# Key-value products of two heads: alternating heads at every step instead of one head after the other

## The chip, the cores and the metric

The kernel runs on one core of a Trainium2 chip. The metric is device time in microseconds (us), median of several executions. The trace and the page come from one profiled execution of the kernel before the change.

## The reference

Three stages follow one another: a linear attention, a gated feed-forward layer over all tokens, and a mixture of experts in which each token goes to one expert.

```python
q_s = softmax(q, over head_dim);  k_s = softmax(k, over the sequence)
kv  = einsum('bhsd,bhse->bhde', k_s, v)        # one 64 x 64 matrix per head
x   = einsum('bhsd,bhde->bhse', q_s, kv)       # 4 batches x 8 heads x 576 x 64 -> 2304 tokens x 512
x   = (sigmoid(x @ w_gate) * (x @ w_val)) @ w_out        # d_ff = 1536
out[i] = gate(i) * relu(x[i] @ w1[e]) @ w2[e],  e = argmax(x[i] @ w_route)   # 8 experts, 1024 wide
```

The change touches the line `kv` alone. All data are 32-bit floats.

## The kernel before, in words

**Attention.** The 8 heads of a batch are taken in 4 pairs (p = 0 to 3). The 576 positions of a head lie as 96 partitions times J = 6 steps. Each pair goes through stages named by letters, and each engine has its own share of a stage: *pre* (VectorE takes maxima of keys, L709, and of queries, L712; GpSimd subtracts those of the queries, L421), *A* and *B* (TensorE turns the key maxima, L968 and L972; VectorE subtracts them, L719), *E* and *K* (ScalarE exponentials of queries, L541, and keys, L544), *Q* (VectorE sums of the queries, L738 to L742, GpSimd division, L424), *C* (the product of keys and values), *D0* and *D1* (TensorE turns the queries, L987; ScalarE copies them out, L549), and *X* (queries times the 64 x 64 matrices, L994; ScalarE and VectorE split the result into a high and a low part, L554 and L733).

**Stage C** is the one that changes. For head h2 = 0, 1 of the pair and step j = 0 to 5, a matmul at L979 has 96 x 64 exponentials of keys as its stationary side and 96 x 65 values as its moving side. The 65th column holds ones and so gives the sum that divides. Head 0 accumulates into partitions 0 to 63 of a PSUM bank, head 1 into partitions 64 to 127 of the same bank. Each of these 12 matmuls appears in the trace as two weight loads and two matmul instructions, so a stage C is 24 loads and 24 matmuls. The last matmul alone increments `kv_summed`. VectorE waits for it (L723), and then divides into `kv_bd` (L725, L729). SyncE waits for it before it refills key and value buffers (L310 and L326).

**Schedule.** For batch 0 all stages run ahead of everything else in the order of the list FIRST_ATTENTION, which has C of pairs 0, 1, 2, 3 in it; VectorE also makes low parts of first weights there (L748, `wg_lo`), after ScalarE has made the high ones (L559, `wg_hi`). For batches 1 to 3 the stages are put as fillers between the matmuls of the feed-forward layer: a loop runs three times, and each pass has an odd tile (288 tokens) and an even tile. The table ATTENTION gives each stage a place (f, m) in the odd tile: C of the four pairs is at (4,1), (5,1), (9,1) and (10,1), that is, between the output matmuls of column block f and the value matmuls of f. So there are 4 products C ahead of the loop and 12 in it.

**The feed-forward tile.** For each of 12 blocks f: 12 gate matmuls into `gate_ps` (L947 to L949), 12 output matmuls of an earlier block into `acc_ps` (L1019 to L1021), 12 value matmuls into `val_ps` (L947 to L949). Beside them, ScalarE does the exponential (L573), VectorE one addition, one reciprocal and the product with the values (L754, L756, L760), ScalarE and GpSimd the high and low parts (L582, L431). VectorE takes up its own part of the attention stages at the same places in its own order.

**After the loop** come the last tile, the routing, and the experts (matmuls L1138 to L1140), which have no stage C.

Of the kernel before, what the change touches and what calls it, by code (L numbers as in the profile page):

```python
# [19 lines left out]
def linear_attention_moe_moe(nc, q, k, v, w_gate, w_val, w_out, w_route, w1, w2, out, capacity):  # L20
# [12 lines left out]
    J = S // G  # L33
# [19 lines left out]
    with ExitStack() as ctx:  # L53
# [214 lines left out]
        def k_of(p, first):  # L268

            if first and p >= 2:  # L270
                part = 2 * J * DH * (p - 2)
                return shared[0:G, part:part + 2 * J * DH].rearrange("g (h j d) -> g h j d", h=2, j=J)
            return k_buf[:, p % 2]

        def q_of(p, first):

            if first and p >= 2:
                part = 2 * J * DH * p
                return shared[0:G, part:part + 2 * J * DH].rearrange("g (j h d) -> g j h d", h=2, j=J)
            return q_buf[:, p % 2]  # L280

        def bank_of(kind, first, p):

            if not first:
                return misc_ps if kind in ("A", "D0") else attn_ps
            even = {"A": misc_ps, "B": gate_ps, "C": val_ps, "D0": acc_ps[0], "D1": acc_ps[1], "X": attn_ps}
            odd = {"A": misc_ps, "B": gate_ps, "C": attn_ps, "D0": acc_ps[2], "D1": acc_ps[3], "X": misc_ps}
            return (odd if p % 2 else even).get(kind)
# [651 lines left out]
        def _(pe):  # L940
# [16 lines left out]
            def take(bank, semaphore, count):  # L957
                if bank.name in last_read:
                    pe.wait_ge(*last_read[bank.name])
                last_read[bank.name] = (semaphore, count)  # L960

            def attend(b, h, kind, p, first=False):
                n, s = PAIRS * b + p, p % 2
                bank = bank_of(kind, first, p)
                if kind == "A":
                    take(bank, k_maxed, n + 1)
                    pe.wait_ge(k_parted, n + 1)
                    pe.transpose(bank[:, 0:G], k_part[:, s, :], ident[0:G, 0:G]).then_inc(k_max_turned, 1)  # L968
                if kind == "B":
                    take(bank, k_shifted, n + 1)  # L970
                    pe.wait_ge(k_maxed, n + 1)
                    pe.transpose(bank[0:G, 0:P], k_max[:, s:s + 1].to_broadcast([P, G]), ident[:, :]).then_inc(k_max_spread, 1)  # L972
                if kind == "C":
                    take(bank, kv_ready, 2 * n + 2)
                    pe.wait_ge(k_exped, n + 1)
                    pe.wait_ge(v_loaded[s], 64 * b + 32 * (p // 2) + 32)
                    for h2 in range(2):
                        for j in range(J):
                            mm = pe.matmul(bank[DH * h2:DH * (h2 + 1), 0:DH + 1], k_of(p, first)[:, h2, j, :], v_buf[:, s, h2, j, :],  # L979
                                           start=j == 0, stop=j == J - 1)  # L980
                    mm.then_inc(kv_summed, 1)
                if kind in ("D0", "D1"):
                    m, js = int(kind[1]), J // 2
                    take(bank, qT_ready, 2 * n + m + 1)
                    pe.wait_ge(q_normed, n + 1)
                    for j in range(js):
                        mm = pe.transpose(bank[:, G * j:G * (j + 1)], q_of(p, first)[:, js * m + j].rearrange("g h d -> g (h d)"), ident[0:G, 0:G])  # L987
                    mm.then_inc(q_turned, 1)
                if kind == "X":

                    take(bank, x_lo_set, KC * (2 * b + h) + p + 1)
                    pe.wait_ge(qT_ready, 2 * n + 2)
                    pe.wait_ge(kv_ready, 2 * n + 2)
                    pe.matmul(bank[:, 0:HALF], kv_bd[:, p, :], q_T[:, p, HALF * h:HALF * (h + 1)],  # L994
                              start=True, stop=True).then_inc(x_summed, 1)
# [79 lines left out]
            for kind, p in FIRST_ATTENTION:  # L1075
                attend(0, 0, kind, p, True)

            tile(0, lambda f, m: [attend(0, 1, kind, p) for kind, p in EVEN_X.get((f, m), [])], before=False)
            pe.wait_ge(wo_lo_set, FC // 2)
            pe.wait_ge(wr_loaded, 16)  # L1080
            with pe.Fori(0, B - 1) as i:
                last_read.clear()

                def odd(f, m):
                    for kind, p in ATTENTION.get((f, m), []):
                        attend(i + 1, 0, kind, p)
                    for kind, g in ODD_ROWS.get((f, m), []):
                        rows(i, 0, kind, g)

                def even(f, m):  # L1090
                    for kind, p in EVEN_X.get((f, m), []):
                        attend(i + 1, 1, kind, p)
                    for kind, g in EVEN_ROWS.get((f, m), []):
                        rows(i, 1, kind, g)
                parity[0] = 1
                tile(2 * i + 1, odd)
                parity[0] = 0
                tile(2 * i + 2, even)
# [103 lines left out]
```

## Time and profile before

| | us |
|---|---|
| median of 3 runs | 833.96 (832.7 to 834.91) |
| profiled execution, span from first to last instruction | 832.1 |
| TensorE matmul busy in that span | 778.8 (94%) |
| VectorE / ScalarE / GpSimd busy | 500.0 / 261.9 / 232.6 |

The profiled execution's own time is shown only as its span; the runs' times include what lies around it. Busy time of TensorE counts matmuls in flight, so overlapping ones count once. A timeline row gives start, length, engine, line, operation and the count of merged instructions. The length runs to the end of the last of them, and matmul ends are modelled.

### The profile page before, as it was taken

What the parts mean: (1) busy time and instruction counts of PE and PEld (TensorE: products, weight loads), DVE (VectorE), ACT (ScalarE), POOL (GpSimd) and SP (SyncE); (2) the same over time, 40 slices, a digit from 0 to 9 for tenths busy, and PEclk for the clock granted to TensorE, in tenths of its full rate; (3) what the DMA queues carried; (4) which work ended last, traced back from release to release, by engine and by line L of the source; (5) the groups of instructions that cost most, each with busy time, mean ns of one, the idle gap of its engine ahead of it and who ended that gap; (6) DMA issues with size and microseconds to landing.
All of it is one profiled execution on the core that took longest, in us unless ns stands there. A gap on an engine that the chain in (4) does not pass through costs nothing.

```text
span 832.1 us, 16520 instructions
## 1 busy us (share of the span) xinstructions
PE 778.8 (94%) x6081; PEld 764.7 (92%) x6081; DVE 500.0 (60%) x843; ACT 261.9 (31%) x531; POOL 232.6 (28%) x236
## 2 busy tenths in 40 slices
PE   2899999999999999999999999996399999999995
PEld 1799999999999999999999999995399999999995
DVE  7787689666577866659867665555334525435421
ACT  2744242322133333114332212124123423335211
POOL 4666333121323321224222131113204033131111
PEclk9999999999999999999999999997599999999998
DMA  9998312103004000301310100017254515410001
GB/s 205 299 322 35 69 44 58 30 2 85 16 3 101 10 21 10 91 4 27 75 29 1 30 1 2 2 29 225 67 198 128 162 47 162 136 57 28 28 29 30
DMA packets 83775, 60.32 MB, mean 72 GB/s; under 512 B 46836, under 2 KB 73464, under 8 KB 83704
## 3 DMA queue, kind: packets, MB, share of 16 engines
q1 hardware_dynamic: 79672, 49.88, 23.7%
q0 software_dynamic: 4032, 9.47, 3.9%
q8 instruction: 47, 0.77, 0.4%
q14 instruction: 24, 0.20, 0.1%
HBM read 45.12 MB, written 14.21 MB: 71 GB/s over the span
## 4 chain that ended last, share of the span: by engine, by line
PE 87%; DVE 5%; issue 4%; DMA 2%; POOL 1%; ACT 0%; SPq 0%; DVEq 0%; POOLq 0%
PE gate_ps L947 8%; PE val_ps L947 8%; PE gate_ps L949 8%; PE val_ps L949 8%; PE gate_ps L948 8%; PE val_ps L948 8%; PE acc_ps L1019 6%; PE acc_ps L1021 6%; PE acc_ps L1020 6%; PE acc_ps L1138 4%; PE acc_ps L1140 4%; PE acc_ps L1139 4%; PE attn_ps L979 2%; PE misc_ps L1052 2%; DVE k_part L709 2%
## 5 line engine op out<-in xcount | busy, mean ns | idle before, releaser
L756 DVE RECIPROCAL act_buf<-act_buf 128x288 f32<-128x288 f32 x96 | 187.5, 1953 | 3.3
L431 POOL TENSOR_TENSOR h_lo<-act_buf,h_hi 128x288 fp32r<-128x288 f32 x96 | 77.4, 806 | 354.0 <-ACT h_hi L582 354.0
L582 ACT ACTIVATE h_hi<-act_buf 128x288 fp32r<-128x288 f32 x96 | 42.7, 445 | 276.4 <-DVE act_buf L760 276.4
L947 PE MATMUL gate_ps<-x_hi,wg_hi 128*128 128x288 f32 x384 | 120.3, 313 | 3.0 <-issue 3.0
L947 PE MATMUL val_ps<-x_hi,wv_hi 128*128 128x288 f32 x384 | 117.8, 307 | 0.7 <-DVE act_buf L760 0.7
L1019 PE MATMUL acc_ps<-h_hi,wo_hi 128*128 128x288 f32 x384 | 117.0, 305 | 0.7 <-POOL h_lo L431 0.7
L949 PE MATMUL gate_ps<-x_hi,wg_lo 128*128 128x288 f32 x384 | 114.2, 297 | 0.0
L949 PE MATMUL val_ps<-x_hi,wv_lo 128*128 128x288 f32 x384 | 113.7, 296 | 0.0
L1021 PE MATMUL acc_ps<-h_hi,wo_lo 128*128 128x288 f32 x384 | 113.3, 295 | 0.0
L1020 PE MATMUL acc_ps<-h_lo,wo_hi 128*128 128x288 f32 x384 | 113.2, 295 | 0.0
L948 PE MATMUL gate_ps<-x_lo,wg_hi 128*128 128x288 f32 x384 | 112.9, 294 | 0.0
L948 PE MATMUL val_ps<-x_lo,wv_hi 128*128 128x288 f32 x384 | 112.7, 293 | 0.0
L754 DVE TENSOR_SCALAR act_buf<-act_buf 128x288 f32<-128x288 f32 x96 | 35.0, 365 | 82.7 <-ACT act_buf L573 82.2
L947 PEld LDWEIGHTS gate_ps<-x_hi,wg_hi 128*128 128x128 f32 x384 | 72.6, 189 | 5.1 <-issue 3.4
L1138 PE MATMUL acc_ps<-h_hi,w_hi 128*128 128x288 f32 x256 | 76.0, 297 | 0.0
L1140 PE MATMUL acc_ps<-h_hi,w_lo 128*128 128x288 f32 x256 | 75.5, 295 | 0.0
L1139 PE MATMUL acc_ps<-h_lo,w_hi 128*128 128x288 f32 x256 | 75.5, 295 | 0.0
L948 PEld LDWEIGHTS gate_ps<-x_lo,wg_hi 128*128 128x128 f32 x384 | 73.3, 191 | 0.9
L947 PEld LDWEIGHTS val_ps<-x_hi,wv_hi 128*128 128x128 f32 x384 | 72.6, 189 | 1.6 <-DVE act_buf L760 0.9
L1019 PEld LDWEIGHTS acc_ps<-h_hi,wo_hi 128*128 128x128 f32 x384 | 72.4, 189 | 1.4 <-POOL h_lo L431 0.9
L1020 PEld LDWEIGHTS acc_ps<-h_lo,wo_hi 128*128 128x128 f32 x384 | 72.7, 189 | 0.5
L948 PEld LDWEIGHTS val_ps<-x_lo,wv_hi 128*128 128x128 f32 x384 | 73.0, 190 | 0.0
(196 smaller groups left out, 1673.0 us busy)
## 6 DMA issues: line engine op xcount, KB each, us to landing
w_raw<-in_moe_w SPq DMA_DIRECT2D x32, 512.0 KB, 5.0
v_buf<-in_v SPq DMA_DIRECT2D x32, 144.0 KB, 3.8
out_rows<-zeros SPq DMA_DIRECT2D x1, 4608.0 KB
moe_rows<-shared SPq DMA_DIRECT2D x24, 192.0 KB, 2.1
k_buf<-in_k SPq DMA_DIRECT2D x14, 288.0 KB, 4.0
q_buf<-in_q SPq DMA_DIRECT2D x28, 144.0 KB, 3.4
wg_raw<-in_moe_w_gate SPq DMA_DIRECT2D x6, 512.0 KB, 7.7
wv_raw<-in_moe_w_val SPq DMA_DIRECT2D x6, 512.0 KB, 8.9
```

Source lines behind the costliest of these rows:

```text
L431: pool.tensor_tensor(h_lo[:, f % H_SLOTS, :], act_buf[:, f % 2, :], h_hi[:, f % H_SLOTS, :].bitcast(F32), ALU.subtract).then_inc(h_lo_set, 1)
L582: act.activation(h_hi[:, f % H_SLOTS, :], act_buf[:, f % 2, :], ACT.Copy).then_inc(h_hi_set, 1)
L756: dve.reciprocal(buf, buf).then_inc(gate_step, 1)
L947: pe.matmul(ps, whi, xhi, start=n == 0, stop=False)
L948: pe.matmul(ps, whi, xlo, start=False, stop=False)
L949: mm = pe.matmul(ps, wlo, xhi, start=False, stop=last)
L1019: pe.matmul(ps, wo_hi[:, f, cols], h_hi[:, s, :], start=f == 0, stop=False)
L1020: pe.matmul(ps, wo_hi[:, f, cols], h_lo[:, s, :], start=False, stop=False)
L1021: pe.matmul(ps, wo_lo[:, f, cols], h_hi[:, s, :], start=False, stop=f == FC - 1).then_inc(out_summed, 1)
L1138: pe.matmul(ps, w2_hi[:, f, cols], h_hi[:, h, :], start=f == 0, stop=False)
L1139: pe.matmul(ps, w2_hi[:, f, cols], h_lo[:, h, :], start=False, stop=False)
L1140: pe.matmul(ps, w2_lo[:, f, cols], h_hi[:, h, :], start=False, stop=f == FC2 - 1).then_inc(y_summed, 1)
```

## The change

The two loops of stage C change places. The same 24 loads and 24 matmuls are issued with the same operands, the same start and stop flags and the same single increment. Only their order differs: before, the 12 instructions of head 0 and then the 12 of head 1; after, two of head 0, two of head 1, two of head 0, and so on.

```diff
-                    for h2 in range(2):
-                        for j in range(J):
+                    for j in range(J):
+                        for h2 in range(2):
                             mm = pe.matmul(bank[DH * h2:DH * (h2 + 1), 0:DH + 1], k_of(p, first)[:, h2, j, :], v_buf[:, s, h2, j, :],
                                            start=j == 0, stop=j == J - 1)
                     mm.then_inc(kv_summed, 1)
```

## Rows read from the trace of the kernel before

**Rows 1.** The page: busy time by engine, and the chain that ended last.

```profile
PE 778.8 (94%) x6081; PEld 764.7 (92%) x6081; DVE 500.0 (60%) x843; ACT 261.9 (31%) x531; POOL 232.6 (28%) x236
...
PE 87%; DVE 5%; issue 4%; DMA 2%; POOL 1%; ACT 0%; SPq 0%; DVEq 0%; POOLq 0%
```

**Rows 2.** Waits, 100 to 440 us: us in total, times, longest us.

```profile
DVE kv_den L723 <- PE attn_ps L979: 7.0, 9, 0.9
PE gate_ps L947 <- issue: 3.0, 2, 1.7
```

**Rows 3.** Line 979: duration ns min/median/max, first and last start.

```profile
L979 PE MATMUL attn_ps<-v_buf,k_buf x312: 219/222/371, 20.8 to 433.1; 96*64 96x65 f32 x156
```

**Rows 4.** TensorE timeline around the loop's first C, in stretches of growing length.

```profile
117.61 0.29 PE L1021 MATMUL acc_ps<-h_hi,wo_lo 128*128 128x288 f32 x1
117.84 0.33 PE L979 MATMUL attn_ps<-v_buf,k_buf 96*64 96x65 f32 x2
117.84 0.56 PE L979 MATMUL attn_ps<-v_buf,k_buf 96*64 96x65 f32 x6
117.84 1.44 PE L979 MATMUL attn_ps<-v_buf,k_buf 96*64 96x65 f32 x24
```

**Rows 5.** Line 979 at instants (2 ns windows): matmuls (x) and loads (x) in flight.

```profile
118.20:118.20 0.00, 0.00 (x4) 0.00 (x3) 1.00 0.56 128
118.60:118.60 0.00, 0.00 (x7) 0.00 (x4) 1.00 1.12 256
118.80:118.80 0.00, 0.00 (x4) 0.00 (x2) 1.00 0.00 0
```

**Rows 6.** TensorE timeline where C of pairs 2 and 3 meet.

```profile
27.52 0.32 PE L979 MATMUL val_ps<-v_buf,shared 96*64 96x65 f32 x1
27.58 0.32 PE L979 MATMUL attn_ps<-v_buf,shared 96*64 96x65 f32 x1
27.62 0.32 PE L979 MATMUL val_ps<-v_buf,shared 96*64 96x65 f32 x1
```

**Rows 7.** VectorE timeline after the loop's products: idle time before in brackets.

```profile
121.18 0.46 DVE L760 TENSOR_TENSOR act_buf<-val_ps,act_buf 128x288 f32<-128x288 f32 x1 [0.87 <-PE val_ps L949]
126.22 0.16 DVE L723 TENSOR_SCALAR kv_den<-attn_ps 128x1 f32<-128x1 f32 x1 [0.50 <-PE attn_ps L979]
128.08 0.46 DVE L760 TENSOR_TENSOR act_buf<-val_ps,act_buf 128x288 f32<-128x288 f32 x1 [0.68 <-PE val_ps L949]
151.61 0.16 DVE L723 TENSOR_SCALAR kv_den<-attn_ps 128x1 f32<-128x1 f32 x1 [0.91 <-PE attn_ps L979]
```

**Rows 8.** Key load that follows the second C, and its first reader.

```profile
126.21 0.54 SPq L310 DMA_DIRECT2D k_buf<-in_k  x1
...
133.82 1.53 DVE L709 TENSOR_REDUCE k_part<-k_buf 96x128 f32<-96x768 f32 x1
```

**Rows 9.** Timelines ahead of the loop: TensorE, VectorE, ScalarE.

```profile
15.16 0.59 PE L979 MATMUL val_ps<-v_buf,k_buf 96*64 96x65 f32 x3
15.16 0.80 PE L979 MATMUL val_ps<-v_buf,k_buf 96*64 96x65 f32 x5
20.84 2.49 PE L979 MATMUL attn_ps<-v_buf,k_buf 96*64 96x65 f32 x24
...
17.69 0.16 DVE L723 TENSOR_SCALAR kv_den<-val_ps 128x1 f32<-128x1 f32 x1 [0.31 <-PE val_ps L979]
23.37 0.16 DVE L723 TENSOR_SCALAR kv_den<-attn_ps 128x1 f32<-128x1 f32 x1 [1.21 <-PE attn_ps L979]
28.42 1.16 DVE L748 TENSOR_TENSOR wg_lo<-wg_raw,wg_hi 128x1024 fp32r<-128x1024 f32 x1
...
22.59 0.84 ACT L541 ACTIVATE shared<-shared 96x768 f32<-96x768 f32 x1 [3.88 <-POOL shared L421]
27.00 1.07 ACT L559 ACTIVATE wg_hi<-wg_raw 128x1024 fp32r<-128x1024 f32 x1
```

**Rows 10.** Stretch where the experts begin: busy by engine, granted clock, DMA.

```profile
596.00:603.00 7.00, 6.64 (x32) 6.64 (x33) 2.39 (x6) 3.00 (x6) 1.89 (x3) 0.51 0.32 88
```

## Prediction

> **What bounds the kernel now.** The page comes first: TensorE has matmuls in flight for 94% of the span, VectorE is busy for 60%, and the chain that ended last is 87% TensorE [rows 1]. So in the loop, time taken from TensorE's queue is time of the kernel, as long as nothing that runs beside it was about to become late. The list of waits comes second, for the stretch that holds the loop: the only waits of TensorE worth the name are two of 3.0 us together at the loop's ends; it is VectorE that waits for TensorE, and for stage C alone 7.0 us in 9 of 12 cases [rows 2]. The reader is to see that TensorE doesn't wait for the others here and the others do wait for it.
>
> Third, line 979 itself. A matmul of this form typically lasts 222 ns, 219 the least [rows 3], so the question is how far apart they start. The timeline of the loop's first C, cut after 2, 6 and 24 matmuls, answers it [rows 4]. Two are over after 0.33 us: the second starts 0.33 - 0.22 = 0.11 after the first, since its load isn't there yet. Six are over after 0.56: (0.56 - 0.33) / 4 = 0.0575 us from start to start, one after the other. At that pace 24 would take 0.33 + 22 x 0.0575 = 1.60 us. They take 1.44. Some 0.16 us, about three steps, is missing, and the instants show where: 4 matmuls are in flight at 118.20, 7 at 118.60, 4 again at 118.80 [rows 5]. In the middle of the product, where head 0 ends and head 1 begins, the two run side by side for a few steps. The same is plain at the start of the kernel, where C of pair 2 (`val_ps`, ends with head 1) meets C of pair 3 (`attn_ps`, begins with head 0): matmuls of the two start in turn at 27.52, 27.58, 27.62 us [rows 6], one every 0.05 us, where one product alone starts one every 0.108 us by the working below [rows 9]. So matmuls that write partitions 0 to 63 and matmuls that write 64 to 127 do overlap, and they do so only near the seam, because further back everything that is waiting belongs to the same half.
>
> **The change part by part.** *Nothing is added or removed*: 24 loads, 24 matmuls, one increment, the same waits ahead of the first. What moves is that each pair of instructions of head 1 now stands two places behind its counterpart of head 0, so that a seam is always near.
>
> *A product in the loop.* Each half needs its 12 matmuls one after the other: 0.33 + 10 x 0.0575 = 0.91 us from first start to last end. If the halves run side by side all through, that is the whole product, against 1.44 [rows 4]: 0.53 us saved. Bounds: no less than 0.91 us is possible while each half keeps its pace, so 0.53 is the upper end. The lower end is no overlap at all, 1.60 us, a loss of 0.16. I take the upper end, because it is nearest to rows 5 and 6: at 118.60 the count is 7 where two full streams would have 8, and around 27.6 the spacing is half of one stream's. What enters and leaves the product (0.23 us from the last 128-column matmul's start to the first of C, [rows 4]) stays, since there is still one change of shape each way.
>
> One page speaks for a smaller gain. The Trainium skill ("TensorE: Matmul & The Clock Gate", Part 3) gives 2.38 times for three column tiles run together, which is 0.79 of ideal; by an estimate from that figure the 0.575 us behind the first two matmuls would become 0.73 and the saving 0.37 a product, 4.5 us in the loop in place of 6.4. Rows 5 and 6 show no such loss in the short overlap there is.
>
> *Sum in the loop.* 12 products x 0.53 = 6.4 us, if all of it lies on the path. What it runs beside: VectorE must be able to follow. Behind the first C, VectorE has 0.87 us to spare before it takes the values; behind the second, 0.50 before L723 and 0.68 before the values; behind the third, 0.91 before L723 [rows 7]. Each product moves its own neighbourhood by 0.53, and what went before has already moved VectorE's start along with it. So 0.34 is left behind the first, 0.50 turns to about nothing (0.03 of the 0.53 sticks at L723, and is made up before the values), and 0.38 is left behind the third. What is late next is VectorE's stretch from 128 us on, two long reductions and the reciprocals, which begins when the values are there (the third of [rows 7]), so it moves along too. SyncE's key load behind the second C is issued at 126.21 and its reader starts at 133.82 [rows 8]; both hang on the same product, so the 7.6 us between them stay. The queue behind that load holds other loads with the same release. If a cover were gone, the cost is at most the 0.53 of that place.
>
> *The four products ahead of the loop.* They run at the slower pace: three matmuls are over after 0.59 us and five after 0.80, which is (0.80 - 0.59) / 2 = 0.105 us a step or a little more, and a matmul lasts 0.32 [rows 6, 9]. I count 0.108, so the fifth starts 0.48 after the first: 0.16 for the first interval and three times 0.108. Side by side: 0.16 + 10 x 0.108 + 0.32 = 1.56 us, against 2.49: 0.93 saved each. Of pair 0's, VectorE uses only the 0.31 it was idle; with these, pair 1's product ends 0.31 + 0.93 = 1.24 earlier, and VectorE was idle there for 1.21 [rows 9]. Then ScalarE decides: from the exponential of pair 3 at 22.59 on it works almost without a break, and that start moves by 0.31 only, so the high part of the first weights ends at 28.07 - 0.31 = 27.76 and VectorE's low part starts at about 27.8, not 28.42. That is 0.6 us. Pairs 2 and 3 are waited for behind it and add nothing. Bounds: 0 and 1.2.
>
> *Sum.* 6.4 + 0.6 = 7.0 us off the profiled execution's span of 832.1, which makes 825.1. The median of the runs shown is 1.9 above that span, so 827.0 us. On the other side of the sum stands TensorE's clock. It falls to the lower level after idle stretches and returns some time into the next burst: where the experts begin, it was 0.51 for the whole of 596 to 603 us [rows 10]. Everything now arrives some 7 us earlier and the return may come sooner or later within a burst. I put 1.5 us either way on that.
>
> **The rivals.**
>
> *Half of it* (831). The overlap holds only part of the time, because the queue can't supply both halves at once. In steady overlap a load and its matmul must come every 0.0575 / 2 = 0.029 us. What rows 5 prove is less: 24 steps of 0.0575 shortened by three put the beginning of the overlap near 118.4, so 12 matmuls were supplied in about 0.52 us, 0.043 each. At that rate a product takes 23 x 0.043 + 0.22 = 1.21 us, 0.23 saved, 2.8 in the loop and 0.2 ahead of it. For it: no longer overlap is in the trace. Against it: the seam between pairs 2 and 3 has the same few steps of overlap at half the pace, so it is a place in the queue that limits it and not a rate of supply.
>
> *Another engine takes it back* (830). If VectorE's stretch behind the second C didn't move, the first two products of each pass would count for nothing: 6 x 0.53 = 3.2 less, 3.8 gained. For it: VectorE works from 128 us on almost without a break. Against it: it begins 0.68 us late because of TensorE.
>
> *No overlap* (836). The seam overlaps because one half's run had its loads far ahead; with the halves mixed, matmuls go one by one. That loses 0.16 x 12 = 1.9 us and the little gained now at the start. It is also how it would look if the change didn't do what it says. Against it: rows 6, where the two halves run in turn.
>
> *Slower* (843). Each switch between halves exposes the load of the next matmul, as the first of a product does: 0.11 us in place of 0.0575. A product would be 12 x 0.0575 + 11 x 0.11 + 0.22 = 2.1 us, 0.68 more, 8.2 in the loop and about 1.3 ahead of it. With the overlap kept it decides from 0.53 / 22 = 24 ns a switch on. For it: the first matmul after a change of shape pays just this. Against it: at the seam head 1's start costs head 0 nothing, and loads of both halves are in flight together (4, where one half has 2 or 3, rows 5).
>
> The Trainium skill ("TensorE: Matmul & The Clock Gate", Part 3) has the rule behind this rival: a load runs beside matmuls only if it goes to other rows of the array, and here both heads use the same 96 rows. By that rule every load would be exposed and the time about 850. The trace disagrees already: loads run beside matmuls of the same rows all through the product (3 beside 4 at 118.20, rows 5).
>
> **How the numbers follow.** The forecast has 0.73; its own range is 825 to 829.5, by the bounds of the start and the clock. Half has 0.06, another engine 0.08, no overlap 0.08, slower 0.05. A difference of 0.3%, 2.5 us, is about what can be told from none here. The first three cases lie beyond it, but half only just, so 0.03 of their 0.87 go to no change; no overlap lies mostly inside (0.07 of 0.08), slower beyond it on the other side: 0.84 faster, 0.10 same, 0.06 slower. The range reaches from the forecast's lower end over both middle cases: 824.5 to 831.2.
>
> **What would show it.** Each C in the loop should last about 0.91 us, not 1.44, with 7 or 8 matmuls in flight from its second step to its end; durations of 219 to 222 ns should stay. The idle time before L723 in the loop should fall from 7.0 us to under 3. The first `wg_lo` should start near 27.8 us. Wrong: a C over 1.2 us (no overlap, or exposed loads, told apart by the count in flight), or C at 0.91 and new waits of TensorE for VectorE between 125 and 145 us.

## The result and the profile after

| | us |
|---|---|
| before, median of 11 runs | 834.01 (832.7 to 835.92) |
| after, median of 11 runs | 829.34 (827.39 to 834.64) |
| ratio after / before | 0.9948, 95% interval 0.9931 to 0.9965 |
| profiled execution after: span | 827.1 (before 832.1) |

The change makes the kernel faster by 4.7 us. The forecast was 827.0 in a range of 824.5 to 831.2. What each product does is as forecast. What the four products ahead of the loop do to the rest of the start is not: there it loses 2.9 us in the two profiles, where 0.6 was to be won.

The page after, first busy time by engine, then the chain that ended last. TensorE has 8 us less of matmuls in flight than in [rows 1]; GpSimd and ScalarE have about what they had. VectorE has 2.9 us more, most of which is time kept out of its work at the start (below).

```profile
PE 770.8 (93%) x6081; PEld 755.2 (91%) x6081; DVE 502.9 (61%) x843; ACT 261.6 (32%) x531; POOL 231.3 (28%) x236
...
PE 86%; DVE 5%; issue 4%; DMA 2%; POOL 1%; ACT 1%; SPq 0%; DVEq 0%; POOLq 0%
```

The waits of 100 to 440 us after, which answer to [rows 2] (us in total, times, longest). VectorE waits for stage C 2.4 us instead of 7.0. TensorE's largest wait is 3.1 us in total, where it was 3.0.

```profile
PE gate_ps L947 <- issue: 3.1, 2, 1.6
...
DVE kv_den L723 <- PE attn_ps L979: 2.4, 6, 0.4
```

TensorE around the loop's first stage C after, in stretches of growing length, against [rows 4]. The product takes 0.92 us, not 1.44; 4 matmuls are over after 0.34 us and 10 after 0.51.

```profile
120.48 0.29 PE L1021 MATMUL acc_ps<-h_hi,wo_lo 128*128 128x288 f32 x1
120.70 0.34 PE L979 MATMUL attn_ps<-v_buf,k_buf 96*64 96x65 f32 x4
120.70 0.51 PE L979 MATMUL attn_ps<-v_buf,k_buf 96*64 96x65 f32 x10
120.70 0.92 PE L979 MATMUL attn_ps<-v_buf,k_buf 96*64 96x65 f32 x24
```

All matmuls of line 979 in the k_buf pairs after (duration ns min/median/max): each lasts what it did in [rows 3].

```profile
L979 PE MATMUL attn_ps<-v_buf,k_buf x312: 219/222/370, 20.7 to 429.9; 96*64 96x65 f32 x156
```

Instants of that product after, as in [rows 5]: matmuls (x) and loads (x) of line 979 in flight. 6 to 8 matmuls from the first quarter to the end, where before there were 4 away from the seam.

```profile
120.90:120.90 0.00, 0.00 (x6) 0.00 (x4) 1.00 0.56 128
121.10:121.10 0.00, 0.00 (x6) 0.00 (x4) 1.00 0.56 128
121.30:121.30 0.00, 0.00 (x8) 0.00 (x6) 1.00 0.56 128
```

VectorE after the loop's first three products, against [rows 7]; brackets give the idle time before. Of 0.87 us, 0.32 is left behind the first product; the second L723 no longer waits at all; of 0.91 there is 0.40 left at the third. The spare time was used up as the working had it and just sufficed.

```profile
123.52 0.46 DVE L760 TENSOR_TENSOR act_buf<-val_ps,act_buf 128x288 f32<-128x288 f32 x1 [0.32 <-PE val_ps L949]
128.04 0.16 DVE L723 TENSOR_SCALAR kv_den<-attn_ps 128x1 f32<-128x1 f32 x1
129.88 0.46 DVE L760 TENSOR_TENSOR act_buf<-val_ps,act_buf 128x288 f32<-128x288 f32 x1 [0.66 <-PE val_ps L949]
152.92 0.16 DVE L723 TENSOR_SCALAR kv_den<-attn_ps 128x1 f32<-128x1 f32 x1 [0.40 <-PE attn_ps L979]
```

The key load behind the second product and its reader, against [rows 8]: 128.50 to 135.64, 7.1 us apart instead of 7.6. SyncE had a value load to issue until 128.41, so the key load came 0.46 behind L723 and not together with it. VectorE was not idle ahead of the reader, so nothing waited for it there.

```profile
128.50 0.57 SPq L310 DMA_DIRECT2D k_buf<-in_k  x1
...
135.64 1.51 DVE L709 TENSOR_REDUCE k_part<-k_buf 96x128 f32<-96x768 f32 x1
```

Now the start, against [rows 9]: VectorE and one row of ScalarE, then GpSimd, then TensorE after. Pair 1's product lasts 1.57 instead of 2.49, VectorE's wait for it falls from 1.21 to 0.30, and the first `wg_lo` begins at 27.78, as forecast. (In this execution the first product already began 0.28 later, at 15.44 against 15.16. From there on the start of `wg_lo` moved by 0.92 and not by 0.64, so that the figure was hit is in part chance.) But it lasts 4.62 us instead of 1.16. It began while GpSimd was in a division (27.52 to 28.99), and GpSimd went straight on to `wv_lo` (28.95 to 31.32). VectorE ends 1.08 us after that. TensorE's next product then waits for VectorE (3.78 us for `kv_bd`).

```profile
22.31 0.16 DVE L723 TENSOR_SCALAR kv_den<-attn_ps 128x1 f32<-128x1 f32 x1 [0.30 <-PE attn_ps L979]
27.22 0.22 DVE L742 RECIPROCAL q_stat<-q_stat 96x12 f32<-96x12 f32 x1
27.78 4.62 DVE L748 TENSOR_TENSOR wg_lo<-wg_raw,wg_hi 128x1024 fp32r<-128x1024 f32 x1 [0.34 <-ACT wg_hi L559]
```

```profile
26.72 1.03 ACT L559 ACTIVATE wg_hi<-wg_raw 128x1024 fp32r<-128x1024 f32 x1
```

```profile
27.52 1.47 POOL L424 TENSOR_TENSOR shared<-shared,q_stat 96x768 f32<-96x768 f32 x1 [0.36 <-DVE q_stat L742]
28.95 2.37 POOL L447 TENSOR_TENSOR wv_lo<-wv_raw,wv_hi 128x1024 fp32r<-128x1024 f32 x1
```

```profile
20.69 1.57 PE L979 MATMUL attn_ps<-v_buf,k_buf 96*64 96x65 f32 x24
34.38 1.32 PE L994 MATMUL attn_ps<-q_T,kv_bd 128*128 128x288 f32 x2 [3.78 <-DVE kv_bd L729]
38.37 0.85 PE L947 MATMUL gate_ps<-x_hi,wg_hi 128*128 128x288 f32 x1
566.01 0.29 PE L1021 MATMUL acc_ps<-h_hi,wo_lo 128*128 128x288 f32 x1
```

Before, the same division of GpSimd began after VectorE's `wg_lo` (28.42 to 29.58), and it was GpSimd that took longer, 2.32 us instead of 1.47. The fences show VectorE, GpSimd and TensorE of the kernel before.

```profile
28.27 0.22 DVE L742 RECIPROCAL q_stat<-q_stat 96x12 f32<-96x12 f32 x1
```

```profile
28.57 2.32 POOL L424 TENSOR_TENSOR shared<-shared,q_stat 96x768 f32<-96x768 f32 x1 [0.37 <-DVE q_stat L742]
```

```profile
35.71 0.51 PE L947 MATMUL gate_ps<-x_hi,wg_hi 128*128 128x288 f32 x1
569.26 0.29 PE L1021 MATMUL acc_ps<-h_hi,wo_lo 128*128 128x288 f32 x1
```

So the first gate matmul is 2.66 us late, and the loop's first C comes at 120.70 instead of 117.84. From there to the last output matmul it is 445.3 us after (566.01 - 120.70) and 451.4 before (569.26 - 117.84): the loop gives back 6.1. The profiles of the experiments below agree on this: the stretch is 444.8 to 445.3 us in the six executions in which heads alternate at every step of the loop, and 451.1 to 451.4 in the three with the old order there.

From the last output matmul to the end of the span it is 261.1 us after and 262.8 before. The experts' matmuls begin at 592.44 (26.4 us behind the last output matmul) instead of 596.36 (27.1). The granted clock comes back from 0.50 about 4.2 us into this burst after, and 6.5 us before; at the lower level these matmuls start 0.24 us apart, at the higher 0.13. So 0.7 us comes from the earlier beginning and about 1.0 from the clock. Neither is work that the change touches. The rows hold what those of [rows 10] do, in other stretches (busy time of TensorE, of its weight loads, of VectorE, ScalarE and GpSimd, then the granted clock): the first of the kernel before, then two of after.

```profile
572.20:602.80 30.60, 10.42 (x50) 8.97 (x50) 14.36 (x42) 10.50 (x16) 8.52 (x10) 0.50 0.53 142
```

```profile
569.40:596.60 27.20, 8.01 (x38) 6.65 (x39) 13.72 (x40) 9.20 (x14) 8.53 (x10) 0.50 0.54 149
590.00:597.00 7.00, 4.56 (x24) 4.56 (x25) 1.83 (x4) 1.64 (x4) 3.21 (x5) 0.53 0.43 133
```

### The profile page after: what moved, and what is told of

Same layout as the page of the kernel before. It is cut to its first block, busy times and chain, and to the rows that moved or that the text cites. A ratio compares the mean times of both kernels' runs of the same rounds, so it can differ in the third digit from the quotient of the medians.

```text
span 827.1 us, 16520 instructions
## 1 busy us (share of the span) xinstructions
PE 770.8 (93%) x6081; PEld 755.2 (91%) x6081; DVE 502.9 (61%) x843; ACT 261.6 (32%) x531; POOL 231.3 (28%) x236
## 4 chain that ended last, share of the span: by engine, by line
PE 86%; DVE 5%; issue 4%; DMA 2%; POOL 1%; ACT 1%; SPq 0%; DVEq 0%; POOLq 0%
PE gate_ps L947 8%; PE val_ps L947 8%; PE gate_ps L949 8%; PE val_ps L949 8%; PE gate_ps L948 8%; PE val_ps L948 8%; PE acc_ps L1019 6%; PE acc_ps L1021 6%; PE acc_ps L1020 6%; PE acc_ps L1138 4%; PE acc_ps L1140 4%; PE acc_ps L1139 4%; PE misc_ps L1052 2%; DVE k_part L709 2%; PE attn_ps L994 2%
```

## The experiments

**The port theory.** VectorE's subtraction in `wg_lo` reads two operands in SBUF, the on-chip memory, and the theory is that it can't run while GpSimd reads there; whichever begins first keeps the other out. The change brought the release of GpSimd's division forward by 1.05 us (L742 ends at 27.44, before at 28.49), and that of `wg_lo` by 0.32 only (ScalarE's `wg_hi` ends at 27.75, before at 28.07), and so turned their order round. Such a block is what the Trainium skill ("SBUF — State Buffer", Who interferes with whom) states of a VectorE instruction with two SBUF inputs and a GpSimd instruction that reads SBUF: the second to start is blocked, not slowed. The trace agrees (4.62 = 31.32 - 27.78 + 1.08). The prediction did not use it. **Rivals:** the loop gives less than it seems; or the start is late because TensorE, with shorter products, runs longer at a slow pace there (0.85 us for the first gate matmul instead of 0.51; the row of the granted clock says 1.00 for 36.2 to 40.2 us after and does not show this).

**Alternating in the loop only.**

```diff
-                    for j in range(J):
-                        for h2 in range(2):
+                    for h2, j in ([(h2, j) for h2 in range(2) for j in range(J)] if first else [(h2, j) for j in range(J) for h2 in range(2)]):
```

> Heads alternate in the 12 products of the loop only; the 4 ahead of it keep the old order. Port theory (the loss ahead of the loop comes from VectorE's first wg_lo waiting for GpSimd): the start is as in the kernel before, first wg_lo near 28.4 us and 1.2 us long, first gate matmul near 35.7 us, and the loop alone gives 12 x 0.52 = 6.2 us, so about 6 us less than before (828). Rival, the loop itself gives back part of it: about 4.5 us less than before, as the full change does.

Measured: 827.33 us against 833.82, ratio 0.9922 (0.9907 to 0.9938): 6.5 us less. The full change gave 4.7, timed on another occasion (0.9948; the intervals overlap a little). The span is 825.9. VectorE and GpSimd at the start are as before, first `wg_lo` short and GpSimd's division long:

```profile
28.60 1.16 DVE L748 TENSOR_TENSOR wg_lo<-wg_raw,wg_hi 128x1024 fp32r<-128x1024 f32 x1
```

```profile
28.75 2.32 POOL L424 TENSOR_TENSOR shared<-shared,q_stat 96x768 f32<-96x768 f32 x1 [0.37 <-DVE q_stat L742]
```

The first gate matmul came at 36.70, 1 us later than in the profile of before although the code up to there is the same. That much the start differs from one execution to another; here it goes together with a slower TensorE (0.86 us for that matmul, not 0.51). Against this start the change is 1.7 us late, not 2.7.

**Alternating ahead of the loop only** (the two lists the other way round).

> Heads alternate in the 4 products ahead of the loop only. Port theory: wg_lo starts near 27.8 us and lasts about 4.6, the first gate matmul comes 2 to 3 us later than before, and the kernel is 1.5 to 3 us slower than before (836). The prediction's own account of the start: 0.6 us faster (833.4), wg_lo 1.2 us long.

Measured: 835.95 us, ratio 1.0048 (1.0023 to 1.0074): slower, and clear of the noise. `wg_lo` in this kernel:

```profile
27.47 4.60 DVE L748 TENSOR_TENSOR wg_lo<-wg_raw,wg_hi 128x1024 fp32r<-128x1024 f32 x1 [0.35 <-ACT wg_hi L559]
```

The first gate matmul is at 38.04, 2.3 us later than in the profile before and 1.3 later than with alternation in the loop only. The two halves of the change thus have opposite signs. By the medians they add to -4.4 us (-6.5 + 2.1), against -4.7 for both together; by the ratios to -2.5 (0.9922 x 1.0048 = 0.9970), since some runs of this kernel are much longer (up to 843.78).

**GpSimd's division put behind `wg_lo`,** with the full change.

```diff
                 if kind == "Q":
                     pool.wait_ge(q_step, 3 * (PAIRS * b + p + 1))
+                    if is0(b) and p == PAIRS - 1:
+                        pool.wait_ge(wg_lo_set, 1)
```

> The full change, and GpSimd's division of pair 3's queries ahead of the loop waits for VectorE's first wg_lo. Port theory: wg_lo starts near 27.8 us and lasts 1.2 instead of 4.6, the first gate matmul comes at 35 to 36 us instead of 38.4, and the kernel takes 1.5 to 3 us less than with the full change alone (about 826.5). Rival, the slower TensorE clock ahead of the loop makes the loss: wg_lo is short but the first gate matmul still comes after 37.5 us, and less than 1 us is won.

Measured: 827.01 us, ratio 0.9924 (0.9907 to 0.9942). `wg_lo` is short again, GpSimd follows it, and the gate matmuls begin 2.5 us earlier than with the change alone (VectorE, GpSimd, TensorE; the added lines shift the numbers by two):

```profile
27.42 1.23 DVE L750 TENSOR_TENSOR wg_lo<-wg_raw,wg_hi 128x1024 fp32r<-128x1024 f32 x1 [0.36 <-ACT wg_hi L561]
30.60 3.07 DVE L750 TENSOR_TENSOR wg_lo<-wg_raw,wg_hi 128x1024 fp32r<-128x1024 f32 x1
```

```profile
28.80 1.47 POOL L426 TENSOR_TENSOR shared<-shared,q_stat 96x768 f32<-96x768 f32 x1 [2.02 <-DVE wg_lo L750]
30.23 2.36 POOL L449 TENSOR_TENSOR wv_lo<-wv_raw,wv_hi 128x1024 fp32r<-128x1024 f32 x1
```

```profile
35.88 0.85 PE L949 MATMUL gate_ps<-x_hi,wg_hi 128*128 128x288 f32 x1
```

The first gate matmul still takes 0.85 us, as in the change alone, and yet it comes 2.5 us earlier: TensorE's slow pace falls as the main cause. The second `wg_lo` shows the same block: it begins at 30.60 inside GpSimd's `wv_lo` (to 32.59) and ends 1.08 us after it.

**The change and this wait once more, side by side.**

> The change as it is, on the same chip as the next kernel, since the first two timings were not taken side by side. 829 (about 4.5 us less than before), first wg_lo over 4 us.

> The change with GpSimd's division of pair 3's queries behind the first wg_lo, once more and beside the change itself. Port theory: 1.5 to 3 us less than the change, 827. Rival, the 2.3 us between the first two timings came from the chips: less than 1 us apart.

Measured: 828.3 us (ratio 0.9945, 0.9928 to 0.9961) and 827.0 (0.9924, 0.9910 to 0.9939). The difference is 1.3 us, between the 1.5 to 3 of the port theory and the rival's less than 1, and the intervals overlap a little, so the time alone doesn't settle its size. In the profiles the wait brings the first gate matmul from 38.09 to 35.96, the loop's first C from 120.19 to 118.32, and the last output matmul from 565.14 to 563.15. That is 2.0 us as far as the end of the feed-forward layer. From there to the end it is 260.0 and 261.2 us: the granted clock is back 3.4 us into the experts' burst in the first and 5.8 us in the second, which takes back 1.2 of the 2.0 in these two executions.

**Changing heads after three steps.**

```diff
-                    for j in range(J):
-                        for h2 in range(2):
+                    for h2, j in [(h2, 3 * jj + j) for jj in range(J // 3) for h2 in range(2) for j in range(3)]:
```

> All 16 products change heads after three steps (6 matmuls) instead of after one. If the second half can start only when its matmul is the fourth behind the one that starts, as at the seam before, head 1 begins two matmuls after head 0 (0.17 us) and a product in the loop lasts about 1.05 us, with some gaps in flight. If any distance within a product would do, it lasts 0.92 as with single steps. If alternating pairs is what makes the overlap, it lasts over 1.2.

Measured: 831.73 us in a single execution, which says little by itself. A product in the loop takes 1.09 us, 0.35 less than before, and the stretch from the loop's first C to the last output matmul is 447.0 us, 4.4 less (12 x 0.35 = 4.2). TensorE, the first four matmuls and all of them:

```profile
120.87 0.45 PE L978 MATMUL attn_ps<-v_buf,k_buf 96*64 96x65 f32 x4
120.87 1.09 PE L978 MATMUL attn_ps<-v_buf,k_buf 96*64 96x65 f32 x24
```

With one stream the fourth matmul would start 0.11 + 2 x 0.0575 = 0.225 us after the first. Here the fourth to start is head 1's first, 0.45 - 0.27 = 0.18 after the first, right behind head 0's third. It is the 7th of the queue and starts with the 3rd. So a matmul of the other half can start when the one four places ahead of it in the queue does; over the 6 matmuls of a block that leaves the second half waiting at the beginning and the first at the end. The seam of pairs 2 and 3 before [rows 6] shows the same at the slower pace: pair 3's first matmul, the 25th of the two products, begins at 27.41, with pair 2's 21st (25.56 + 2.16 - 0.32 = 27.40).

```profile
25.56 2.16 PE L979 MATMUL val_ps<-v_buf,shared 96*64 96x65 f32 x21
27.41 0.37 PE L979 MATMUL attn_ps<-v_buf,shared 96*64 96x65 f32 x1
```

**The same order into one half.** Ahead of each stage C an extra product of the same 24 matmuls, heads alternating, all into partitions 0 to 63 of spare columns.

```diff
                     for j in range(J):
                         for h2 in range(2):
+                            pe.matmul(bank[0:DH, 256:256 + DH + 1], k_of(p, first)[:, h2, j, :], v_buf[:, s, h2, j, :],
+                                      start=(h2, j) == (0, 0), stop=(h2, j) == (1, J - 1))
+                    for j in range(J):
+                        for h2 in range(2):
```

> The full change plus a second product ahead of each stage C: the same 24 matmuls in alternating order of heads, but all into partitions 0 to 63 (spare columns of the bank, never read). If the overlap comes from the two halves of the columns, the extra product shows no overlap: 24 matmuls at 0.0575 us, 1.60 us in the loop, and the kernel takes 16 us more or so. If alternating the heads' weights alone did it, the extra product would take 0.92 us.

Measured: 848.36 us in a single execution. The extra product (L979) and the real one (L983) on TensorE in the loop:

```profile
122.82 1.55 PE L979 MATMUL attn_ps<-v_buf,k_buf 96*64 96x65 f32 x23
124.16 0.27 PE L983 MATMUL attn_ps<-v_buf,k_buf 96*64 96x65 f32 x1
124.21 0.22 PE L979 MATMUL attn_ps<-v_buf,k_buf 96*64 96x65 f32 x1
124.27 0.86 PE L983 MATMUL attn_ps<-v_buf,k_buf 96*64 96x65 f32 x23
```

The extra one lasts from 122.82 to 124.43, 1.61 us, as one stream of 24 would. Alternating the heads' operands does nothing by itself. These matmuls also add into one place of the bank, so one could put it down to that. The seam with the real product speaks against it. One real matmul starts at 124.16, right behind the extra product's 23rd and 0.05 us before its last. It takes 0.27 us, as the first matmul of a half does, and four places behind the 23rd stands head 1's first, which goes to the other half. Head 0's first stands two places nearer. It adds into another place than the extra product but goes to the same half, and it did not start early. So the half decides and not the place of the sum. The trace doesn't name the half; that this matmul is head 1's is read from its place and its duration.

**Later pieces.** The wait as above, and the weight pieces 2 to 4 split behind stage X of pair 3 on all three engines.

```diff
-        SPLIT_AFTER = {("K", 3): 0, ("C", 2): 1, ("C", 3): 2, ("D1", 3): 3, ("X", 3): 4}
+        SPLIT_AFTER = {("K", 3): [0], ("C", 2): [1], ("X", 3): [2, 3, 4]}
 ...
-                if (kind, p) in SPLIT_AFTER:
-                    split_piece(SPLIT_AFTER[kind, p])
+                for n in SPLIT_AFTER.get((kind, p), []):
+                    split_piece(n)
```

> The full change, GpSimd's division of pair 3's queries waiting for the first wg_lo, and the splitting of weight pieces 2 to 4 moved behind stage X of pair 3 on all three engines. Port theory: VectorE's second wg_lo (3.1 us long beside GpSimd's wv_lo, ahead of x_lo) no longer stands before x_lo, the first gate matmul comes at 33.5 to 34.5 us instead of 35.9, and 1 to 2.5 us are won against the run with the wait alone: 824.5 to 826. Rival: the first tile then waits for the later pieces and gives it back (827 or more).

Measured: 829.16 us, ratio 0.9942 (0.9929 to 0.9955), 2.1 more than with the wait alone (timed on another occasion), so the rival was right. The gate matmuls begin at 35.31, later than I expected. ScalarE then makes three high parts before it takes the first gate result (L575):

```profile
36.03 1.05 ACT L561 ACTIVATE wg_hi<-wg_raw 128x1024 fp32r<-128x1024 f32 x1
36.98 1.05 ACT L561 ACTIVATE wv_hi<-wv_raw 128x1024 fp32r<-128x1024 f32 x1
37.93 1.05 ACT L561 ACTIVATE wo_hi<-wo_raw 128x1024 fp32r<-128x1024 f32 x1
38.88 0.40 ACT L575 ACTIVATE act_buf<-gate_ps 128x288 f32<-128x288 f32 x1
```

TensorE then stands idle for 3.25 us up to 44.49, and its granted clock is 0.50 for 44.8 to 48.1 us. In the kernel before it was 0.50 for 36.3 to 39.6 us, so such a fall is not new; how much of the 2.1 us each of the two makes is not shown.

**The same with the old order of heads.**

> The same wait and the same move of pieces 2 to 4, but every product keeps the old order of heads. If the order of work ahead of the loop and the alternation are separate gains: 1 to 2.5 us less than before (832), and 6.2 us behind the run that has both. If the alternation needs the new order of work: no gain here.

Measured: 836.38 us, ratio 1.0029 (1.0014 to 1.0045). That is 2.2 us slower than before, not faster. The wait and the move of the pieces together cost 2.2 with the old order; the move alone costs 2.1 with the new. The alternation is worth 7.2 us beside them (836.38 - 829.16, timed side by side). These two kernels differ in the order of heads alone, and in both GpSimd's division is held behind `wg_lo`. In their profiles the loop's first C comes 0.76 us earlier (120.52 against 121.28) and the loop takes 6.4 us less (445.1 against 451.4). That is what the forecast of 6.4 + 0.6 = 7.0 was: where GpSimd's place can't change, it holds.

The best version is the full change with GpSimd's wait (827.0 in both timings). Alternating in the loop alone (827.3) is as good within what can be told.

## Why the prediction was right, and where it was wrong

**A product.** 0.91 us forecast, 0.92 measured in all 12 of the loop, 1.56 forecast and 1.57 measured in the 4 ahead of it. The bound from one half's pace and the instants near the seam gave the size without a price from elsewhere. By the estimate from the Trainium skill's figure for three column tiles ("TensorE: Matmul & The Clock Gate", Part 3) it would have been 1.06; the trace disagrees, with 0.92. The half-way rival (a supply of 0.043 us) falls with 0.92, and so does the slower rival: with a switch behind every second matmul the product lasts as long as one half alone was reckoned to. The in-flight count is 6 to 8, not 7 or 8.

**The sum in the loop.** 6.4 forecast; 6.1 in the profile after and 6.5 in the time of the kernel that alternates in the loop only. The cover was there: behind the second product VectorE's idle time ahead of L723 went from 0.50 to nothing, and no new wait of TensorE came.

**The start: the step that failed.** "VectorE's low part starts at about 27.8, not 28.42. That is 0.6 us." It started at 27.78. Its duration was taken over as 1.16 us from the row of before without asking what GpSimd would be doing at that moment. [Rows 9] left GpSimd out altogether, though its row of before (2.32 us for an instruction that takes 1.47 elsewhere) and the second `wg_lo` (2.79 us) showed the two engines holding each other up. So the term was a loss of 2.9 us in the two profiles, not a gain of 0.6, and outside its bounds of 0 to 1.2. Up to 1 us of the 2.9 goes with TensorE's slow pace, by the kernel that alternates in the loop only; by the medians the alternation at the start alone costs 2.1 us. One wait on GpSimd takes back 1.3 us by the medians taken side by side and 2.0 in their profiles. The bounds should have reached to one or two GpSimd instructions of 1.47 and 2.37 us on the losing side.

**The clock.** 1.5 us either way were set aside. In the profile after, the part behind the feed-forward layer is 1.7 us shorter, a little beyond that. Together: -6.1 + 2.9 - 1.7 = -4.9, against -5.0 in the span. The 1.7 was luck: this part was 262.8 us in the profile before, the longest of all eleven profiles, and 260.0 to 262.3 in the others, without regard to the order of heads. Without it the span would have been 828.8, still inside the range with 1.9 added. The prediction's own range of 825 to 829.5 is also a little wider than its bounds: 0.6 at the start and 1.5 of clock either way reach from 824.9 to 829.1, and 829.34 lies just outside.

**The other rivals.** That another engine takes it back was right in kind and wrong in place: it happened ahead of the loop, not behind the second product, and left the start 3.5 us worse than forecast in the two profiles. That there is no overlap falls.

What stays open: the runs of the changed kernel spread more (827.39 to 834.64) than those with the wait (825.96 to 828.94 in both timings), and so do those of the kernel with alternation at the start alone (to 843.78) and of the old order with later pieces (to 842.49). No trace here shows such a long one.

## What to carry to other kernels

Matmuls into different halves of the output partitions overlapped here when the one of the other half was at most four places back in the queue: alternate them one by one, and a product of two 64-column halves takes little more than one of them (0.92 us against the 0.91 worked out for one). When a shorter step brings other engines' work forward, ask of each instruction of VectorE and GpSimd near it which of the two now starts first: a duration read from the old trace holds only while that order holds. A change that is good in the loop can be bad in the start; time the two parts apart.

## What the runs showed of the hardware that was not expected

VectorE, once kept out by GpSimd, did not get in between two GpSimd instructions that follow each other. In the change's trace it waited through a 1.47 us and a 2.37 us instruction, from 27.78 to 31.32, and only then did its own 1.08 us; the kernel with alternation at the start alone shows the same, 4.60 us.

How far TensorE looks ahead in its queue for a matmul of the other half is short, and by these traces it goes by places and not by time: four matmuls, at 0.0575 us a step (the 7th with the 3rd in blocks of 6, head 1's first with the 23rd behind the extra product) as at 0.108 (the 25th with the 21st where pairs 2 and 3 meet). That a matmul starts ahead of others that stand before it in the queue is plain at this last place, where the two products have different names: pair 3's first starts at 27.41, ahead of pair 2's at 27.52 and 27.62.
